# The softmax row sum moved from ScalarE's accumulator into the probability-value matmul

**Trace summary.** The page is one execution under the profiler, slowest core; times in us unless marked ns, Lnnn a source line. Parts: engine busy times, 40 slices in busy tenths (PEclk is TensorE's granted clock), DMA queues, the critical chain, the costliest instruction groups (busy, mean ns, idle before and its releaser), DMA issues. The chain is left out here.

```text
span 705.8 us, 12869 instructions
## 1 busy us (share of the span) xinstructions
PE 632.7 (90%) x4596; PEld 568.7 (81%) x4596; DVE 429.6 (61%) x786; ACT 403.9 (57%) x767; POOL 296.0 (42%) x277
## 2 busy tenths in 40 slices
PE   2899999999999999699999998617998999999993
PEld 1799999999999998588888887517887988887982
DVE  6588888888888885476465464153564426545620
ACT  3588889888888896354544543203544235544520
POOL 3457676667787874285230000011223031341221
PEclk9999999999999999899999999856999999999998
DMA  5846564655545420091210000027666255666310
GB/s 125 217 113 161 136 165 117 153 126 156 150 114 146 110 69 2 5 332 52 63 41 15 31 15 16 30 80 263 206 204 212 65 195 193 235 211 204 104 36 12
DMA packets 37380, 86.11 MB, mean 122 GB/s; under 512 B 6719, under 2 KB 8895, under 8 KB 37314
## 3 DMA queue, kind: packets, MB, share of 16 engines
q1 hardware_dynamic: 33474, 75.78, 37.1%
q0 software_dynamic: 3840, 9.45, 3.8%
HBM read 53.74 MB, written 12.58 MB: 94 GB/s over the span
## 5 line engine op out<-in xcount | busy, mean ns | idle before, releaser
L560 DVE TENSOR_TENSOR p_lo<-lnt_ps,p_hi 128x384 f16<-128x384 f32 x192 | 104.9, 549 | 24.7 <-ACT p_hi L433 24.6
L433 ACT ACTIVATE p_hi<-lnt_ps 128x384 f16<-128x384 f32 x192 | 91.8, 489 | 34.4 <-PE lnt_ps L676 33.8
L555 DVE TENSOR_REDUCE neg_max<-h_ps 128x1 f32<-128x768 f32 x96 | 91.6, 954 | 20.5 <-PE h_ps L665 19.8
L676 PE MATMUL lnt_ps<-consts,p_exp 128*128 128x128 f32 x576 | 93.3, 277 | 3.1 <-DVE p_lo L560 2.2
L665 PE MATMUL h_ps<-KK,QQ 128*128 128x384 f32 x384 | 92.1, 362 | 0.0
L1261 POOL DMA_INDIRECT out<-x_t,info x24 | 24.3, 1012 | 158.9 <-ACT x_t L1270 125.3
L688 PE MATMUL one_ps<-v_cut,p_hi 128*128 128x192 bf16 x576 | 90.0, 246 | 0.7 <-ACT pv_sb L433 0.7
L457 ACT ACTIVATE p_exp<-h_ps,neg_max 128x768 f32<-128x768 f32 x96 | 86.7, 903 | 1.7 <-DVE neg_max L555 1.7
L689 PE MATMUL one_ps<-v_cut,p_lo 128*128 128x128 bf16 x576 | 87.4, 219 | 0.0
L676 PEld LDWEIGHTS lnt_ps<-consts,p_exp 128*128 128x128 f32 x576 | 69.4, 144 | 12.9 <-issue 5.6
L665 PEld LDWEIGHTS h_ps<-KK,QQ 128*128 128x128 f32 x384 | 63.5, 192 | 0.2 <-issue 0.2
(11 more groups left out here) (225 smaller groups left out, 1692.0 us busy)
## 6 DMA issues: line engine op xcount, KB each, us to landing
w_raw<-in_w SPq DMA_DIRECT2D x40, 512.0 KB, 4.0
x_t<-in_w SPq DMA_DIRECT2D x24, 512.0 KB, 3.6
QQ<-qk_hi SPq DMA_DIRECT2D x32, 192.0 KB, 3.2
KK<-qk_hi SPq DMA_DIRECT2D x32, 192.0 KB, 3.7
qk<-in_qT SPq DMA_DIRECT2D x16, 192.0 KB, 4.0
qk<-in_kT SPq DMA_DIRECT2D x16, 192.0 KB, 4.2
QQ<-qk_lo SPq DMA_DIRECT2D x16, 192.0 KB, 4.0
KK<-qk_lo SPq DMA_DIRECT2D x16, 192.0 KB, 4.0
```

The costliest lines, as they stand in the source:

```text
L433: return nc.scalar.activation(out, in_, ACT.Copy, **kw)
L555: V.tensor_reduce(neg_max[:, g % PB:g % PB + 1], both(s_ps[g % 2]), AX.XY, ALU.max, negate=True).then_inc(max_done, 1)
L560: V.tensor_tensor(p_lo[g % PB][:, TH * i:TH * (i + 1), :], t_ps[i][:, 0:HALF].rearrange("p (k q) -> p k q", q=P), p_hi[g % PB][:, TH * i:T ...
L676: ins = nc.tensor.transpose(t_ps[i][:, P * k:P * (k + 1)], p_exp[g % PX][:, P * kt:P * (kt + 1)], ident)
```

**Timings so far.**

| what | us |
|---|---|
| median of three runs | 708.35 |
| the profiled execution, its own time | 707.61 |
| its span in the profile | 705.8 |
| first and last `total<-denom` (heads 0 and 15) | 42.8 and 282.9 |

**Reference program.**

```python
mask = q_assign[:, :, :, None] == k_assign[:, :, None, :]
scores = scale * np.matmul(q, k.transpose(0, 1, 3, 2))
scores = np.where(mask, scores, -1000000000.0)
scores = scores - np.max(scores, axis=-1, keepdims=True)
attn = np.exp(scores)
attn = attn / (np.sum(attn, axis=-1, keepdims=True) + 1e-09)
return np.matmul(attn, v).astype(np.float32)
```

**Change tried.** v gets a 193rd column of ones, so the products with `p_hi` and `p_lo` both add the row sum into column 192 of the output. `pv_sb` has 194 columns, of which the last holds 1e-9. ScalarE's exp has no `accum_out`. `invert` now waits for the last `pv_sb` copy of its head, adds columns 192 and 193, and runs in step t = LAG = 2 of the next head, after `tops`, instead of at the end of its own head; the last head's runs after the loop.

```diff
+    VW = 3 * D + 1
-        v_cut = [sb(f"v_cut{s}", [P, T, 3 * D], BF16) for s in range(2)]
+        v_cut = [sb(f"v_cut{s}", [P, T, VW], BF16) for s in range(2)]
-        pv_sb = [sb(f"pv_sb{s}", [P, T, 3 * D], F32) for s in range(2)]
+        pv_sb = [sb(f"pv_sb{s}", [P, T, VW + 1], F32) for s in range(2)]
...
-                if t == 0 and h >= 2:
-                    act.wait_ge(inverse, 2 * (h - 1))
                 nc.scalar.activation(as_banks(p_exp[g % PX][:, :]), both(s_ps[g % 2]), ACT.Exp,
-                                     bias=neg_max[:, g % PB:g % PB + 1],
-                                     accum_out=denom[h % 2][:, t, 0:1]).then_inc(exp_done, 1)
+                                     bias=neg_max[:, g % PB:g % PB + 1]).then_inc(exp_done, 1)
...
-                copy(pv_sb[h % 2][:, t, :], pv_ps[:, 0:3 * D]).then_inc(pv_out, 1)
+                copy(pv_sb[h % 2][:, t, 0:VW], pv_ps[:, 0:VW]).then_inc(pv_out, 1)
...
             def invert(h):
                 s = h % 2
-                dve.wait_ge(exp_done, T * (h + 1))
+                dve.wait_ge(pv_out, T * (h + 1))
                 if h >= 2:
                     dve.wait_ge(norm_step, NORM * (h - 1))
-                V.tensor_reduce(total[s][:, :], denom[s][:, :, :], AX.X, ALU.add).then_inc(inverse, 1)
+                V.tensor_reduce(denom[s][:, :], pv_sb[s][:, :, 3 * D:VW + 1], AX.X, ALU.add).then_inc(inverse, 1)
                 dve.wait_ge(inverse, 2 * h + 1)
-                V.reciprocal(recip[s][:, :], total[s][:, :]).then_inc(inverse, 1)
+                V.reciprocal(recip[s][:, :], denom[s][:, :]).then_inc(inverse, 1)
...
             for s in range(2):
-                V.memset(denom[s][:, :, 1:2], 1e-9)
+                V.memset(v_cut[s][:, :, 3 * D:VW], 1.0)
+                V.memset(pv_sb[s][:, :, VW:VW + 1], 1e-9)
...
                         if t == 4:
                             marks(h + 2)
-                    if t == T - 1:
-                        invert(h)
+                    if t == LAG and h >= 1:
+                        invert(h - 1)
             start.top(dve, 0, 0)
+            invert(HEADS - 1)
...
                 for kt in range(T):
-                    mm(pv_ps[:, 0:3 * D], p_hi[g % PB][:, kt, :], vc[:, kt, :], start=kt == 0, stop=False)
-                    ins = mm(pv_ps[:, D:3 * D], p_lo[g % PB][:, kt, :], vc[:, kt, D:3 * D], start=False,
+                    mm(pv_ps[:, 0:VW], p_hi[g % PB][:, kt, :], vc[:, kt, :], start=kt == 0, stop=False)
+                    ins = mm(pv_ps[:, D:VW], p_lo[g % PB][:, kt, :], vc[:, kt, D:VW], start=False,
                              stop=kt == T - 1)
```

More of the change, by code:

```diff
@@ L169, in attention @@
         neg_max = sb("neg_max", [P, PB], F32)
-        denom = [sb(f"denom{s}", [P, T, 2], F32) for s in range(2)]
-        total = [sb(f"total{s}", [P, T], F32) for s in range(2)]
+        denom = [sb(f"denom{s}", [P, T], F32) for s in range(2)]
         recip = [sb(f"recip{s}", [P, T], F32) for s in range(2)]
-        pv_sb = [sb(f"pv_sb{s}", [P, T, 3 * D], F32) for s in range(2)]
+        pv_sb = [sb(f"pv_sb{s}", [P, T, VW + 1], F32) for s in range(2)]
         x_rows = [sb(f"x_rows{s}", [P, T, 2 * D], F32) for s in range(2)]
```

**Predicted.** PE was taken to bound attention, busy 39.66 of 40 us. Twelve heads at 0.6 us, the last two 0.7, columns 0.5, less 0 to 1 for ScalarE: 7 to 8 us slower, 715.5 us, range 709 to 721.

**Effect.** New time over old: 1.0121, so slower.

The changed kernel takes 718.7 us as the median of four runs (714.87 to 720.31), against 709.49 us for the kernel before in its four runs by then: a ratio of 1.0121, with a 95% interval of 1.0085 to 1.016. By that ratio it is slower by about 8.6 us. The profiled execution took 717.02 us, with a span of 715.2 us against 705.8.

A forecast was written before the change was run, and what follows sets the result against it.

The forecast's parts named there:

- the sum of 7 to 8 us: Whole kernel: twelve heads at 0.6 us, the last two 0.7, columns 0.5, less 0 to 1 for ScalarE; slower.
- the term that carried it: PE at the logits: waits 0.5 to 0.6 us a head for delayed scale_q; 7 us over twelve heads.
- VectorE's 0.38 us comes earlier in the same head and is contained in that wait: Moved invert delays PE's transposes up to 0.38 us a head, counted as hidden in PE's 0.5 to 0.6 us logits wait.
- GpSimd's delay: GpSimd's normalise, waiting for the later reciprocal, starts 1.85 us later, delaying cut_v and scale_q behind it.
- its slack of 1.3: Between scale_q's end on GpSimd and PE's logits: 1.4 us in the head shown, 1.3 with the signal.
- PE already waited for the low part at that place: Step 2: PE's transposes at 212.46 already wait for VectorE's low part ending at 212.35, which invert would now precede.
- The accumulator read: ScalarE after each exp: removing the 207 ns read, 19.5 us in all, credited with 0 to 1 us.
- The way to the other side: The 207 ns read stands in the exp-to-PE loop; a quarter of 19.5 us returns, giving 704 us; faster by over 1% 0.07.
- The wider matmuls: PE's products with v: two more columns for each of six key tiles, 1 ns a pair, 0.5 us over 576 pairs.

**Why the prediction was right, by another road.**

The main cause of the loss is where the reciprocal of the row sum is computed, by VectorE's two instructions `invert`. They were moved to step 2 of the next head, where VectorE has no gap and PE waits for its results, and there they also release GpSimd's `normalise` (which adds the three parts of a head's output and multiplies them by the reciprocal) 1.84 us later. With this move alone, and nothing else of the change, the kernel was slower by 1.0% (ratio 1.0101, 1.0068 to 1.0134) and a head took 16.53 us instead of 16.01; with the whole change but the reciprocal in step 1, it was within noise of the kernel before (1.0017, 0.9994 to 1.004). The range of 709 to 721 us held the measured 718.7, and the sum of 7 to 8 us was near the 8.6 that the ratio gives. But the term that carried it did not occur as a wait.

- **The step that failed: "VectorE's 0.38 us comes earlier in the same head and is contained in that wait".** It is the other way round. The prediction let PE wait 0.5 to 0.6 us a head at the logits, which read the q that GpSimd's `scale_q` scales behind `normalise`, and counted VectorE's delay as hidden in it. In the trace of the changed kernel PE doesn't wait at the logits at all; it waits twice a head at the transposes of the exponentials, for VectorE to read the PSUM half that they overwrite (`low`), and these waits grew by 0.54 us a head. A head became 0.61 us longer in all, which uses up GpSimd's delay of 1.84 us less its slack of 1.3: `scale_q` ends 0.13 to 0.16 us before PE starts the logits. With `scale_q` ahead of `normalise` on GpSimd, and so 5.2 us ahead of the logits, no time came back; a head even took 16.85 us.
- **What was mis-sized in it.** VectorE's delay was taken as invert's duration alone, 0.38 us, of which 0.30 reach the next instruction. The other part, 0.25 us a head, was not in the sum: VectorE's product of `lg_eq` and rank (192 elements, both operands in SBUF) took 741 ns on average instead of 490, because `normalise`, shifted by the late reciprocal, runs beside it. When the kernel before got two more such instructions in step 2, with `normalise` left early, a head took 16.19 us: VectorE's delay without the stretch is only a part of the loss. And that PE already waited for the low part at that place was read from an odd head, where the profile records no wait; it held in the even heads (0.37 us). A shift of GpSimd was followed along GpSimd's own chain, but not to what it would run beside.
- **What was right about GpSimd.** Its delay (predicted 1.85 us; it idled 1.84) and its slack of 1.3 us hold. With `normalise` alone made late in the kernel before, PE did wait at the logits, 1.0 us a head, and a head took 16.99 us. In the change the two roads are equally long to within 0.1 us, so the same total came out. That they are is luck: with the product at 945 ns, as with `scale_q` first, a head was 0.84 us longer than before and the same sum would have been too low. Had VectorE delayed PE by less, GpSimd's late `scale_q` would have filled up the difference at the logits, to 1.84 - 1.3, an estimate of 0.5 us a head from these numbers.
- **The accumulator read: 0 to 1 us credited, 0 measured.** With the reads gone and the rest as before, attention from head 1 on took 235.17 us against 235.18. PE and VectorE set the pace, and the 207 ns fell into ScalarE's waits for PE; ScalarE's busy time fell by only about 8 us in 228, as the records of the reads overlap others. The way to the other side, a quarter of the 19.5 us coming back, did not occur.
- **The wider matmuls: 0.5 us predicted.** With the reciprocal in step 1, a head took 0.06 us more than before, about 1 us in all. The price of a pair of matmuls was put too low: 1 ns was predicted, by the rate of the existing columns, and 3.6 to 3.8 were measured from start to start (142.0 in the changed kernel and 142.2 with the reciprocal in step 1, against 138.4), all of it behind the matmul of 193 columns. That is 0.13 to 0.14 us of PE's time a head, of which about half reached the length of a head, because PE waits for VectorE in the even heads anyway. Whether the odd width or something else in the layout costs it, no run tells.
- **Small terms left out.** 0.7 us after the last exp, of which 0.61 is PE waiting for a GpSimd instruction queued behind the late normalise, and 0.55 us of a later start of head 1, which is no sign of the change: in the traces of the other kernels it lies anywhere from 40.42 to 43.66 us, against 39.78 in the kernel before and 40.33 in the changed one.

**What to carry to other kernels.**

An operation of 0.3 us is not cheap or dear by itself: in step 1, where its engine waits for another, it cost nothing, and one step later, where its engine runs without a gap and PE waits for it, it cost 0.52 us a head: its own length, and the rest by way of the engine that it releases. When an instruction moves, look at three things: the gap at the new place, who waits behind it, and what the engines that it releases later will then run beside. And when two roads give the same total, only a run that closes one of them tells which is the cause; here closing the predicted one gave no time back.

**What the runs showed of the hardware.**

VectorE's product with both operands in SBUF and GpSimd's instructions hold one another up, and the order of starting decides who waits. The product took 0.35 us when it started 0.01 us ahead of GpSimd's addition, which then took 1.21 us instead of 1.01; it took 0.78 us when it started 0.45 us into an addition. In the kernel with two more instructions in step 2 it started ahead of a subtraction of `cut_v` and took 0.35 us, and the subtraction 1.01 instead of 0.92. VectorE's low parts, which read one operand from PSUM, took 0.51 to 0.56 us, before and after, beside whatever ran on GpSimd. The Trainium skill states this in "SBUF — State Buffer", section "Who interferes with whom": an instruction of VectorE with two SBUF inputs contends with a GpSimd instruction that reads SBUF, and the later one blocks. The traces agree, in both directions.

They don't let the blocked time be worked out exactly. The product that started at 153.99 ended at 154.77, 0.22 us after the recorded end of the addition at 154.55 and not 0.35 (in the kernel before it started at 213.59, beside a cast recorded from 213.40 to 213.91, and ended at 214.12, 0.21 us after it); and with `scale_q` ahead of normalise it ended at 174.66, in the middle of a `scale_q` recorded from 173.37 to 175.49. The Trainium skill says in "Perfetto Trace Analysis", section "GPSIMD Engine Instruction", that a GpSimd instruction's span in a profile is not to be relied on; these cases fit that, and why the last one let go in its middle stays open.
